# Opening of an attention and feed-forward kernel: w1 and w2 split by result columns, first bonus terms on VectorE, one running order for the feed-forward

**Profiler page.** The page is one execution under the profiler, slowest core; times in us unless marked ns, Lnnn a source line. Parts: engine busy times, 40 slices in busy tenths (PEclk is TensorE's granted clock), DMA queues, the critical chain, the costliest instruction groups (busy, mean ns, idle before and its releaser), DMA issues.

```text
span 885.3 us, 19370 instructions
## 1 busy us (share of the span) xinstructions
PE 844.1 (95%) x8368; PEld 707.2 (80%) x8368; DVE 502.5 (57%) x647; ACT 339.2 (38%) x662; POOL 113.8 (13%) x89
## 2 busy tenths in 40 slices
PE   3777999999999999999999999999999999999998
PEld 2444688777787777777888999999999999999997
DVE  5788686887887887884254633433433333333332
ACT  1452443624534524524344433333323323333332
POOL 3101133133133133131000000000000000000000
PEclk9988999999999999999999999999999999999999
DMA  9752240440441341300302001000000000000000
GB/s 342 274 142 64 52 115 26 91 112 29 91 109 33 91 101 40 91 26 20 161 0 107 1 1 36 1 1 36 1 1 31 6 1 23 14 0 13 22 0 36
DMA packets 12766, 51.81 MB, mean 59 GB/s; under 512 B 1792, under 2 KB 4864, under 8 KB 10960
## 3 DMA queue, kind: packets, MB, share of 16 engines
q1 hardware_dynamic: 12336, 48.63, 19.0%
q10 hardware_dynamic: 288, 1.84, 0.5%
q0 software_dynamic: 64, 0.20, 0.1%
HBM read 45.94 MB, written 4.72 MB: 57 GB/s over the span
## 4 chain that ended last, share of the span: by engine, by line
PE 78%; DVE 12%; issue 5%; ACT 2%; POOL 1%; DMA 1%; DVEq 0%; POOLq 0%; ACTq 0%
PE bank L869 23%; PE bank L669 18%; PE HB L889 11%; PE bank L682 6%; PE bank L889 6%; PE PT L889 6%; DVE X L482 5%; PE bank L756 2%; PE HB L302 2%; PE HB L321 2%; POOL abl L720 1%; PE HB L310 1%; DVE T L486 1%; PE PT L355 1%; DVE XR L565 1%
## 5 line engine op out<-in xcount | busy, mean ns | idle before, releaser
L1066 DVE SCALAR_TENSOR_TENSOR graw<-gt,bank 128x512 f32<-128x512 f32 x95 | 65.3, 688 | 179.9 <-ACT gt L973 179.9
L973 ACT ACTIVATE gt<-bank 128x512 f32<-128x512 f32 x95 | 56.9, 599 | 188.2 <-PE bank L869 188.2
L669 PE MATMUL bank<-xh,w12l 128*128 128x512 f32 x288 | 115.4, 401 | 0.0
L669 PE MATMUL bank<-xh,w12h 128*128 128x512 f32 x288 | 114.1, 396 | 0.0
L869 PE MATMUL bank<-zh,wil 128*128 128x512 f32 x288 | 114.0, 396 | 0.0
L869 PE MATMUL bank<-zl,wih 128*128 128x512 f32 x288 | 113.7, 395 | 0.0
L669 PE MATMUL bank<-xl,w12h 128*128 128x512 f32 x288 | 113.2, 393 | 0.0
L869 PE MATMUL bank<-zh,wih 128*128 128x512 f32 x288 | 111.9, 389 | 0.0
L1068 DVE TENSOR_TENSOR gl<-graw,gh 128x512 fp32r<-128x512 f32 x95 | 65.8, 693 | 66.3 <-ACT gh L977 66.3
L977 ACT ACTIVATE gh<-graw 128x512 fp32r<-128x512 f32 x95 | 60.0, 632 | 72.0 <-DVE graw L1066 72.0
L482 DVE TENSOR_TENSOR X<-X,T 128x1024 f32<-128x1024 f32 x60 | 83.1, 1385 | 2.5
(11 more groups left out here) (121 smaller groups left out, 1576.5 us busy)
## 6 DMA issues: line engine op xcount, KB each, us to landing
nrk<-in_rk SPq DMA_DIRECT2D x11, 768.0 KB, 6.9
X<-in_rkT SPq DMA_DIRECT2D x20, 384.0 KB, 7.1
nv<-in_vp SPq DMA_DIRECT2D x12, 512.0 KB, 4.1
out_y<-osb SPq DMA_DIRECT2D x24, 192.0 KB, 1.9
W<-in_wT SPq DMA_DIRECT2D x22, 192.0 KB, 3.6
w<-in_w3T SPq DMA_DIRECT2D x8, 512.0 KB, 8.3
w12raw<-in_w SPq DMA_DIRECT2D x3, 1024.0 KB, 8.8
wiraw<-in_w_in SPq DMA_DIRECT2D x1, 3072.0 KB, 10.0
```

The costliest lines, as they stand in the source:

```text
L669: last = nc.tensor.matmul((pa if kind == "a" else pb)[:, :], lhs, (xh, xl, xh)[part][par][:, kk, :], start=(i == 0), stop=(i == UP // 2 - 1))
L973: nc.scalar.activation(gt[:], hb[f % 2][:, :], ACT.Relu, bias=3.0).then_inc(act_t, 1)
L1066: nc.vector.scalar_tensor_tensor(graw[:], gt[:], 6.0, hb[f % 2][:, :], ALU.min, ALU.mult).then_inc(dve_g, 1)
```

**Old kernel.**

| what | before |
|---|---|
| time, median of 3 | 886.88 us |
| profiled execution's own time / span | 887.41 / 885.3 us |
| TensorE busy in the span | 844.1 us (95%) |
| VectorE, ScalarE, GpSimd busy | 502.5, 339.2, 113.8 us |
| first fold matmul starts (waited for wo_sb) | 14.02 us |
| TensorE busy in 50 to 60, 60 to 70, 80 to 90 us | 6.31, 7.18, 4.13 us of 10 each |
| granted clock in those stretches | 1.00, 0.66, 0.77 |
| TensorE busy, 90 to 120 us | 30.00 us of 30 |
| VectorE busy, 90 to 120 us | 20.68 us of 30 |
| TensorE, VectorE busy, 120 to 180 us | 59.18, 48.59 us of 60 |
| TensorE busy, 120 to 400 us | 275.0 us of 280 |
| TensorE busy, 400 to 886 us | 481.59 us |

**Reference program.**

```python
# attention with a decaying state: B=4, H=8, S=768, D=48
for t in range(S):
    cur = einsum('bhd,bhe->bhde', u[None] * kt, vt)
    y[:, :, t] = einsum('bhd,bhde->bhe', rt, state + cur)
    state = wt[..., None] * state + einsum('bhd,bhe->bhde', kt, vt)
x = y.transpose(0, 2, 1, 3).reshape(B * S, H * D)   # 3072 x 384
# feed-forward 1: w1, w2 are 384x1024, w3 is 1024x1024, w_out is 1024x384
x = ((x @ w1) * (x @ w2)) @ w3 @ w_out
# feed-forward 2: w_in is 384x2048, w_out2 is 2048x384
h = x @ w_in
out = (h * clip(h + 3, 0, 6) / 6) @ w_out2
```

**Change tried.**

- The bonus terms of round 0 (r\*u\*k, summed to `coef`) are computed by VectorE ahead of its first work on W, and ScalarE makes the diagonals `Dg` of round 0 ahead of round 0. Before, GpSimd made the products, VectorE summed them in slot 1, and ScalarE made `Dg` in slots 1 and 2. u and r, k are loaded by ScalarE's queue ahead of X; before, X came first and u came by GpSimd's queue.
- w1 and w2 are split in eight parts (the column block f of both, all rows), not in six (one block of rows of one matrix). One part stands in round 1, four in round 2, three in round 3. TensorE waits for the part of each f rather than for all at once.
- 56 of the 64 fold steps are in the opening, not 52; their results are split one slot later on ScalarE and VectorE.
- The `d` matmuls of a tile's last two column blocks are put behind the first two column blocks of the next tile, not ahead of them.

```diff
-FOLD_BEHIND = (3, 2, 2, 2, 1, 1, 2, 4, 5)
+FOLD_BEHIND = (4, 3, 2, 2, 2, 1, 2, 4, 4)
...
 def tile_work(m):
-    before = [(k, m - 1, f, i) for k, f, i in LAST_DOWN] if m else FOLD[FOLD_LATE:]
-    return before + [(k, m, f, i) for k, f, i in FF1]
+    out = [] if m else FOLD[FOLD_LATE:]
+    for f in range(KF):
+        out += [("a", m, f, i) for i in range(UP // 2)] + [("b", m, f, i) for i in range(UP // 2)]
+        tile, down = (m, f - LAG) if f >= LAG else (m - 1, KF + f - LAG)
+        if tile >= 0:
+            out += [("d", tile, down, i) for i in range(DOWN)]
+    return out
...
-W12_AT = {1: (0, 1), 4: (2,), 6: (3,), 7: (4, 5)}
+W12_AT = {(1, 8): 0, (2, 0): 1, (2, 2): 2, (2, 4): 3, (2, 7): 4, (3, 0): 5, (3, 2): 6, (3, 4): 7}
...
+        def first_bonus_terms():
+            e.wait_ge(u_in, 16)
+            e.wait_ge(rk_in, 16)
+            ruk = nrk[:, 0]
+            ln.inc(nc.vector.tensor_tensor(ruk, ruk, ub[:].unsqueeze(2).to_broadcast([P, 2, GB, PAIRS * D]), ALU.mult))
+            ln.wait()
+            ruk = ruk.rearrange("t o b c -> t (o b c)")
+            ln.inc(nc.vector.tensor_tensor(ruk, nrk[:, 1].rearrange("t o b c -> t (o b c)"), ruk, ALU.mult))
+            ln.wait()
...
         if slot < 0:
+            first_bonus_terms()
+            bonus(0)
             off_zero(n)
...
-            if n == 0:
-                bonus(0)
...
-                            if m == 0:
-                                pe.wait_ge(dve_w12, 2 * KD)
                             pe.wait_ge(dve_x, B * (m + 1))
                             pe.wait_ge(act_x, B * (m + 1))
+                        if m == 0:
+                            pe.wait_ge(dve_w12, f + 1)
...
+    def w12_columns(tile, f):
+        return tile[:].rearrange("p k (h c) -> p k h c", h=2)[:, :, :, f * P:(f + 1) * P]
...
+        act.dma_start(ub[:].rearrange("p o c -> p (o c)"), u.partition_broadcast(P)).then_inc(u_in, 16)
+        load_rk(act, 0)
         load_x(act, 0)
-        load_rk(act, 0)
...
         square(act, 0)
+        for o in range(2):
+            diagonals(act, 0, o)
         copies(act, 0, 1)
```

More of the change, by code:

```diff
@@ L36 @@
 DOWN = 3 * KD
[L39 to L46, removed]
 LAG = 2
 BUFS = LAG + 1
-FF1 = ff1_order()
 LAST_DOWN = [("d", f, i) for f in range(KF - LAG, KF) for i in range(DOWN)]
@@ L98, in folded @@
 def folded(n, slot):
-    return [x[1] for x in (behind(n, slot) if n >= 0 else FOLD[:FOLD_EARLY]) if x[0] == "fold" and x[2] == KF - 1]
-W12_AT = {1: (0, 1), 4: (2,), 6: (3,), 7: (4, 5)}
+    work = FOLD[:FOLD_EARLY] if (n, slot) == (-1, SLOTS - 1) else behind(n, slot) if n >= 0 else []
+    return [x[1] for x in work if x[0] == "fold" and x[2] == KF - 1]
+W12_AT = {(1, 8): 0, (2, 0): 1, (2, 2): 2, (2, 4): 3, (2, 7): 4, (3, 0): 5, (3, 2): 6, (3, 4): 7}
 def w12_parts(n, slot):
-    return W12_AT.get(slot, ()) if n == 1 else ()
+    return [W12_AT[n, slot]] if (n, slot) in W12_AT else []
 def program(nc, rkT, wT, rk, vp, u, w12, w3T, wo, w_in, w_out2, out):
@@ L445, in act_round @@
             copies(act, n, 2)
-            diagonals(act, n, 0)
+            if n:
+                diagonals(act, n, 0)
         elif slot == 2:
-            diagonals(act, n, 1)
+            if n:
+                diagonals(act, n, 1)
             if n + 1 < ROUNDS:
@@ L573, in bonus @@
         def bonus(m):
-            e.wait_ge(pool_ruk, m + 1)
             if m:
+                e.wait_ge(pool_ruk, m)
                 e.wait_ge(act_dg, 2 * m)
@@ L636, in bonus_terms @@
             nc.gpsimd.tensor_tensor(ruk, nrk[:, 1].rearrange("t o b c -> t (o b c)"), ruk, ALU.mult).then_inc(pool_ruk, 1)
-        if slot < 0:
-            bonus_terms(0)
-        elif slot == 2 and n >= NG:
+        if slot == 2 and n >= NG:
             e.wait_ge(pe_L, 2 * n + 2)
@@ L770, in dve_fold, with act_w12_hi, dve_w12_lo @@
                                 ALU.subtract).then_inc(dve_wf, 1)
[L772 to L784, removed]
+    def w12_columns(tile, f):
+        return tile[:].rearrange("p k (h c) -> p k h c", h=2)[:, :, :, f * P:(f + 1) * P]
+    def act_w12_hi(act, f):
+        for kk in range(KD if f == 0 else 0):
+            act.wait_ge(w12_in[kk], 16)
+        nc.scalar.activation(w12_columns(w12h, f), w12_columns(w12raw, f), ACT.Copy).then_inc(act_w12, 1)
+    def dve_w12_lo(e, f):
+        e.wait_ge(act_w12, f + 1)
+        nc.vector.tensor_tensor(w12_columns(w12l, f), w12_columns(w12raw, f), w12_columns(w12h, f).bitcast(FP32),
                                 ALU.subtract).then_inc(dve_w12, 1)
@@ L852, in _ @@
                 pe_behind(pe, n, slot)
-        pe_ff1(pe, LAST, FF1[:UP // 2], LAST % 2)
-        pe_ff1(pe, LAST - 1, LAST_DOWN, 0)
-        pe_ff1(pe, LAST, FF1[UP // 2:], LAST % 2)
+        for kind, m, f, i in tile_work(LAST):
+            pe_ff1(pe, m, [(kind, f, i)], m % 2)
         def up(s, t, f):
@@ L929, in _ @@
                 act_round(act, n, c, n % NG, slot, c % 2)
-                for it in folded(*was):
+                for it in folded(*slot_before(*was)):
                     act_fold(act, it)
@@ L955, in _ @@
             act_a_copy(act, LAST, f)
-            if f == 0:
+            act_ab_hi(act, LAST, f)
+            if f == LAG - 1:
                 act_y2_out(act, LAST - 1)
-            act_ab_hi(act, LAST, f)
             for q in wi_parts(f):
@@ L1027, in _ @@
                 dve_round(dve, ln, n, n % NG, slot, n // NG % 2)
-                for it in folded(*slot_before(n, slot)):
+                for it in folded(*slot_before(*slot_before(n, slot))):
                     dve_fold(dve, it)
@@ L1113, in _ @@
         lp = Link(pool, pool_link)
-        pool.dma_start(ub[:].rearrange("p o c -> p (o c)"), u.partition_broadcast(P)).then_inc(u_in, 16)
         lp.inc(nc.gpsimd.memset(ident[:], 0.0))
@@ L1135, in _ @@
         pool.wait_ge(u_in, 16)
-        pool_round(pool, lp, 0, 0, -1)
         for n in range(ROUNDS):
```

**After the run.** Faster: a run takes 1.6% less time than it did.

The kernel after takes 872.30 us (median of four runs, 871.05 to 873.13) against 886.67 us for the kernel before in the same sets of runs (four, 885.94 to 887.46): a ratio of 0.9842, 95% interval 0.9828 to 0.9856. That is 14.4 us less. Run again later beside one of the experiments, it took 872.84 us against 886.81 us.

The account below looks back on a forecast made before the run. The prediction took TensorE's fixed work plus its idle time (41 us) to bound the kernel, with VectorE pacing the opening rounds. 886.9 less 9 (opening) less 3 (tile edges) plus 1 (splits) gave near 876 us, range 870.5 to 882.5.

Parts of the forecast that it names:

- TensorE's work was taken as fixed: Whole kernel: TensorE nearly always busy from about 90 us, so the time moves only by idle time taken away, 41 us.
- The third round was to begin 8 us earlier: Opening: with all but the first part of w1 and w2 moved to rounds 2 and 3, round 2 begins about 8 us earlier.
- Four more fold steps early: Opening: four more folds done by round 2, some sharing TensorE with the chain; no size of their own.
- the 9 us of the opening: Opening, rounds 0 and 1 together: 9 us of idle time less.
- The early bonus terms: Round 0: 3.8 us saved against W work starting about 2.7 us later, near 11 us; gain about 1 us.
- The wait for Dg: Round 0: VectorE's wait of 2.85 us goes away with the bonus reduction of 0.94 us, together 3.8 us.
- The order at the tile edges: Feed-forward tiles: other matmuls between a tile's last product and its use can remove four waits for abl, 4.4 us; 3 counted.
- What was given back: Rounds 2 and 3: the splits of w1 and w2 placed there may give back 1 us.
- The strongest way to slower: r and k land at 12 us, chain starts 6 us later, moved splits stall TensorE: about 889 us; slower given 0.04.

**Why the prediction was right, and where it was not.**

**The main cause.** In the kernel before, the low parts of w1 and w2 stood in VectorE's order in the second round of attention (round 1), ahead of the chain of operations that this round waits for. The change moved seven of eight of them to the rounds behind it, in which TensorE is the limit, and the eighth to the end of the second round's list, where it ran after the third round had begun. With this part alone the kernel took 878.3 us, 8.9 us less than before (887.1 us), and the second round took 26.3 instead of 37.0 us; with the change complete but all the parts back in the second round it took 881.1 us, 8.3 to 8.8 us more than the kernel after. The prediction took it for the main cause too, and said 8 us.

**The sum.** The prediction was 876 us with a range of 870.5 to 882.5; measured were 872.3 us. Forecast were 11 us less, measured 14.4. The 3.4 us between come from these steps, which overlap, less what was given back later.

- *TensorE's work was taken as fixed, so that only idle time could go.* This step failed. The same 8368 matmul records took 844.1 us of busy time before and 840.4 after, 3.7 us less. Before, TensorE idled from 80 to 86 us; from 86 to 92 us it had a granted clock of 0.50 and needed 8.80 us for 20 fold records that took 6.72 us at a clock of 1.00 in the kernel after. An idle gap of this length cost its length and then some of the work behind it. The rows with 0.66 and 0.77 lay in the table of before, and I put no price on them.
- *The third round was to begin 8 us earlier once the parts had left the second.* It began 10.5 us earlier with that part of the change alone. The 8 us were read from three stretches of low parts, 2.36, 2.65 and 2.35 us. There was a fourth, of 1.22 us at 70.29 us, so they held 8.6 us; and the 2.65 us were one part, not two, which took 1.22 us elsewhere and ran here beside a product on GpSimd. The rest was TensorE again: behind 4.10 us of idle time its clock was 0.63, the matmuls there took 2.7 us longer than in the kernel after, and VectorE waited 3.04 us for their result, not 0.57.
- *Four more fold steps early were counted inside the 9 us of the opening, with a part lost to the chain.* They had no number of their own and were sized too low. With the old number of early fold steps put back the time rose by 3.4 us: TensorE's wait ahead of the second score matmuls in the second round grew from 1.14 to 2.28 us, and four fold records behind it took 2.93 us instead of 1.56, at a clock of 0.66 instead of 1.00.
- *The early bonus terms were put at about 1 us.* They are worth 1.7 to 2.2 us (with them put back: 874.5 us), but not for the reasons given. I had r and k land near 8 us and VectorE's W work start near 11, which I called 2.7 us later than 8.56 (it would be 2.4); VectorE got r and k at 10.31 and began at 13.17 us, 4.6 us later than before. What made up for it I had not seen: without GpSimd's products beside them two small VectorE operations took 0.23 us each, not 0.93 and 1.78, 2.25 us less. So two terms were off, by 1.9 us and 2.25 us in opposite directions. The wait for Dg, the bonus diagonals, was put at 2.85 us; with the old bonus terms VectorE waited 2.52 us for a fold result that ScalarE makes behind Dg. But without it 1.40 us of idle time came in its place in both profiles of the kernel after, as the second score matmuls of the first round stood behind fold steps at a clock of 0.79. In a kernel with the same first round and a clock of 1.00 there, this gap was not there.

**The order at the tile edges** was put at 3 us, from four waits for `abl`, the low part of a\*b. The size was right, though the 4.4 us that it was taken from are waits of weight loads, and the matmul queue waited 2.7 us: with the old order put back these waits came back, and the time was 875.6 us, 2.7 to 3.3 us more than after. Rounds 4 to 10 together took 234.0 us with the old order and 232.5 and 232.1 us in two profiles of the kernel after.

**What was given back** by splitting w1 and w2 in the rounds where TensorE is the limit was put at 1 us. It was more: from the first score matmuls of round 2 to the start of round 4 TensorE idled 4.2 us in the kernel after, and 0.6 us in the same kernel with all the parts in the second round. This idle time of 3.6 us was mis-sized, not overlooked. TensorE's longest waits in it, 3.2 us in three, are for the scaled r and k of the attention, which VectorE makes.

**The strongest way to slower** that I named was r and k landing at 12 us, with the chain starting 6 us later. They landed half way to that, and VectorE's W work began 4.6 us later, its first update of X 2.3 us later. It did not make the kernel slower: the first round took 25.7 us instead of 28.3, so that the second began 0.3 us earlier than before.

**What to carry to other kernels.**

Ask of each block of preparatory work which engine is the limit in the stage where it stands, not how busy its own engine is on average: here the same VectorE operations made a round that VectorE paces some 10 us longer (36.1 against 26.5 us), and in rounds that TensorE paces they left it 3.6 us of idle time. Moving them was worth 8 to 9 us, and was not free. Where TensorE has idle gaps, count also the matmuls behind each gap at the clock that the profile shows for them, and fill gaps with work that is needed anyway. Parts that fill or remove the same idle time do not add up, so put each one back alone before giving it a number.

**What the runs showed of the hardware.**

- Elementwise products on GpSimd (1.80 us each) slowed VectorE operations that ran beside them: 128x128 took 0.93 and 1.78 us, against 0.23 us each when GpSimd was still. In the second round of the kernel before, a subtraction of 128x1024 took 2.65 us beside such a product and 1.22 us without one. It does not show on all: the reciprocal of 128x256 took 1.75 us in both kernels, though GpSimd's product began in the middle of it in the kernel before.
- Kernels with the same program in round 0 were granted different clocks there. In both profiled executions of the kernel after the clock was 0.79 from 22 to 30 us, and 14 fold records took 6.47 us; with the old tile order, which changes nothing before round 2, and with all column parts in round 1, it was 1.00 and they took 4.78 us. Round 1 then began at 43.95 and 43.68 us instead of 44.97. TensorE had waited 2.17 us ahead of the first score matmuls in the kernel after and 1.01 us with the old tile order, where the 16 fold records ahead of them had taken longer (8.45 us, not 7.30). A difference of a microsecond in one profile is therefore not to be put down to the code without the medians beside it.
- The length of a gap alone did not tell whether the clock fell. Behind 2.40 us of idle time 4 fold records took 1.56 us in round 1 of the kernel before, and 2.52 us in the one with the column split alone; behind 2.82 us in round 0 of the kernel before the clock stayed at 1.00 (30 to 38 us).
